# New order of loads, splits and moves in the first three units of a fused convolution and MLP kernel

### What is the reference?

```python
def _attn_ref(x, weight_gen):
    w = weight_gen - np.max(weight_gen, axis=-1, keepdims=True)
    w = np.exp(w)
    w = w / (np.sum(w, axis=-1, keepdims=True) + 1e-09)
    x_pad = np.concatenate([np.zeros((B, pad, D)), x], axis=1)   # pad = 6
    x_unf = x_pad[:, idx, :].reshape(B, S, K, H, group)          # K = 7 rows
    return np.einsum('bshk,bskhg->bshg', w, x_unf).reshape(B, S, D)

def _moe_ref(x, w_in, w_out):
    h = x @ w_in
    g = h * (1.0 / (1.0 + np.exp(-h)))
    return (g @ w_out).astype(np.float32)
```

### What does the change do?

Queues and loads: the pieces of w_in are dealt out anew over the three queues; both halves of w_out are loaded by SyncE's queue, with one semaphore for each half's main and remainder part. ScalarE rounds x ahead of the third piece of w_in, warms the SiLU table ahead of two low parts, and rounds w_out's parts in other places. VectorE splits the hidden chunks of units 0 and 1 in pairs. In unit 2, TensorE puts the two last pairs of the unit before between the slots of its first pair. The lists of ScalarE and VectorE for units 0 to 2 are written out in a new order. Two warming products less are made. In the diff, ScalarE's three lists are condensed to the numbers of the chunks, and the lists of VectorE are cut.

```diff
-    WARM_PRODUCTS = 8
+    WARM_PRODUCTS = 6
 # SyncE
             load_w_in(sp, 0, 0)
-            load_w_in(sp, 2, 0)
+            load_w_in(sp, 1, 1)
             sp.dma_start(x_win[0][:, HALO + TD // 2:], x_lanes[:, TD // 2:TD]).then_inc(x_right_loaded, 16)
             load_w_in(sp, 3, 0)
...
             move_rem(sp, x_high[0], LEFT, first_high_rem_moved)
-            load_w_out(sp, 0)
-            sp.wait_ge(early_low_rem_moved[0], MOVES)
+            sp.wait_ge(first_low_ready, 2)
+            load_w_out(0)
+            load_w_out(1)
             load_x(1, 1)
...
+                        if first:
+                            sp.wait_ge(early_low_rem_moved[1 + half], MOVES)
                         sp.wait_ge(conv_steps, (WIDE + 2, 3 * WIDE + 2)[half] if first else muls_done(t))
                         load_x(t + 2, half)
 # GpSimd
-            for n in range(1, PIECES):
-                load_w_in(pool, n, 1)
+            load_w_in(pool, 2, 0)
+            load_w_in(pool, 2, 1)
+            load_w_in(pool, 3, 1)
...
-                if unit == 0:
-                    load_w_out(pool, 1)
 # TensorE, unit_steps
+                elif unit == 2:
+                    high_part(unit, 0, half, n, moved, slots=slice(0, 1))
                     second_pair(before_unit, before_t, 6, before_n, last_part=before_last)
+                    high_part(unit, 0, half, n, moved, slots=slice(1, SLOTS))
+                    second_pair(before_unit, before_t, 7, before_n, last_part=before_last)
+                    low_part(unit, 0, half, n, moved)
+                    first_pair(unit, 1, half, n, moved)
 # ScalarE
-            act.dma_start(gen[:, first:], gen_lanes[:, first:2 * JH * K]).then_inc(gen_loaded, 16)
+            load_w_in(act, 1, 0, slice(0, 1))
...
-            load_w_in(act, 1, 0)
+            load_w_in(act, 1, 0, slice(1, SLOTS))
+            act.dma_start(gen[:, first:], gen_lanes[:, first:2 * JH * K]).then_inc(gen_loaded, 16)
...
             take_low(1)
-            round_in(2)
             round_first_x(X_MAIN)
             round_first_x(X_REM)
+            round_in(2)
...
             nc.scalar.activation(gen_exp[:, first:], gen_exp[:, first:], ACT.Exp).then_inc(exp_ready, 1)
+            nc.scalar.activation(warm_silu[:, :], sign_cols[:, :], ACT.Silu)
             take_low(4)
             take_low(5)
             round_in(3)
-            nc.scalar.activation(warm_silu[:, :], sign_cols[:, :], ACT.Silu)
...
+            def unit_0():
+                first_hidden 0..3, round_out(0), 4..5, round_out_rem(0), 6..9,
+                round_out(1), round_out_rem(1), 10..11, round_x_part(1, MAIN), round_x_part(1, REM), 12..15
+            def unit_1():
+                hidden 0..11, round_x_part(2, MAIN), round_x_part(2, REM), 12..15, exponentials(1), copy_parts(0)
+            def unit_2():
+                hidden 0..13, round_x_part(3, MAIN), 14, round_x_part(3, REM), 15
 # VectorE
+            def split_two(done, at, n):
+                dve.wait_ge(g_high_ready, done)
+                two = slice(at, at + 2)
+                nc.vector.tensor_tensor(g_low[:, two, n], g_full[:, two, n], g_high[:, two, n].bitcast(F32), ALU.subtract
+                                        ).then_inc(g_low_ready, 2)
...
                 conv_wide(WIDE, 0, RIGHT, 1)
+                conv_wide(WIDE, 0, RIGHT, 2)
+                conv_wide(WIDE, 0, RIGHT, 3)
                 split_in(LOW_PIECE)
+                conv_wide(WIDE, 0, RIGHT, 4)
+                split_out(0)
+                split_first_pair(0)
+                split_first_pair(2)
+                turn_x(1, RIGHT, 2 * WIDE)
+                split_first_pair(4)
+                split_first_pair(6)
+                split_out_rem(0)
+                split_out_rem(1)
+                split_first_pair(8)
+                split_out(1)
+                split_x_part(1, 0, RIGHT, X_MAIN)
+                split_first_pair(10)
+                split_x_part(1, 0, RIGHT, X_REM)
+                split_first_pair(12)
+                dve.wait_ge(x_loaded[1], 16)
+                dve.wait_ge(x_turned_ready, 2 * 2)
+                next_wide(0)
+                next_wide(1)
+                split_first_pair(14)
+                next_wide(2)
+                next_wide(3)
...
+            def unit_2():
+                softmax_sum(1)
+                softmax_scale(1)
+                split_hidden(2, 0, WHOLE)
+                split_hidden(2, 1, WHOLE)
+                conv_op(3, 0, WHOLE, 0, X_FIRST + 16, 2 * SOFTMAX)
+                take_out(0)
+                turn_out(0, 0, None)
+                split_hidden(2, 2, WHOLE)
...
```

More of the change, by code:

```diff
@@ L84, in conv_mlp_program @@
     FIRST_STEPS = 4 * WIDE
[L85 to L97, removed]
     CONV_AT_T2 = [2, 2, 1, 0, 1, 2, 1, 1] + [0] * 8
-    assert NCONV == 2 * K - 1 == sum(NEXT_AT) + sum(CONV_AT) and sum(FIRST_NEXT_WIDE.values()) + sum(WIDE_AT_1) == 2 * WIDE
-    assert NCONV == sum(CONV_AT_T1) == sum(NEXT_AT_T1) + sum(CONV_AT_T2)
+    assert NCONV == 2 * K - 1 == sum(NEXT_AT) + sum(CONV_AT) == 3 + sum(CONV_AT_T2)
     def ops_at(counts, c, start=0):
@@ L184, in conv_mlp_program @@
         w_in_loaded = [[sem(f"w_in_loaded{n}_{r}") for r in range(2)] for n in range(PIECES)]
-        w_out_loaded = [sem(f"w_out_loaded{n}") for n in range(OUT_HALVES)]
+        w_out_main_loaded = [sem(f"w_out_main_loaded{n}") for n in range(OUT_HALVES)]
+        w_out_rem_loaded = [sem(f"w_out_rem_loaded{n}") for n in range(OUT_HALVES)]
         zeros_set = sem("zeros_set")
@@ L242, in load_halo, with load_w_in @@
             queue.dma_start(x_win[0][lane::BATCH_L, 0:HALO], x_lanes[lane - 1::BATCH_L, RUN_D - HALO:]).then_inc(loaded, 16)
-        def load_w_in(queue, n, r):
+        def load_w_in(queue, n, r, slots=slice(0, SLOTS)):
             cols = slice(n * IN_PIECE, (n + 1) * IN_PIECE)
             of = slice(r * (F // 2) + cols.start, r * (F // 2) + cols.stop)
-            for slot, rows in enumerate((w_in_main[ROW_HALVES[r], of], w_in_main[ROW_HALVES[1 - r], of], w_in_rem_rows[:, of])):
+            given = w_in_main[ROW_HALVES[r], of], w_in_main[ROW_HALVES[1 - r], of], w_in_rem_rows[:, of]
+            for slot, rows in list(enumerate(given))[slots]:
                 queue.dma_start(w_in_raw[ROW_HALVES[r], slot, cols], rows).then_inc(w_in_loaded[n][r], 16)
@@ L254, in out_half @@
             return w.rearrange("p (r c) d -> p r c d", r=2)[:, :, n * chunks:(n + 1) * chunks, :]
[L256 to L259, removed]
         def swap(queue, x, n, moved):
@@ L301, in load_gen, with load_w_out @@
                              ).then_inc(gen_loaded, 16)
+            def load_w_out(n):
+                sp.dma_start(out_half(w_out_raw, n), out_half(w_out_main.rearrange("p (c d) -> p c d", c=CH), n)
+                             ).then_inc(w_out_main_loaded[n], 16)
+                sp.dma_start(out_half(w_out_rem_raw, n), out_half(w_out_rem_cols.rearrange("p (c d) -> p c d", c=CH), n)
+                             ).then_inc(w_out_rem_loaded[n], 16)
             def load_x(t, half):
@@ L352, in pair @@
                     n = RIGHT if first and half == 0 else WHOLE
-                    if first and half == 0:
+                    if first:
                         moves(t, half, n, True)
                     if not last:
+                        if first:
+                            sp.wait_ge(early_low_rem_moved[1 + half], MOVES)
                         sp.wait_ge(conv_steps, (WIDE + 2, 3 * WIDE + 2)[half] if first else muls_done(t))
@@ L362, in pair @@
                             load_gen(i + 1)
+                    if not first:
+                        moves(t, half, n, False)
                     if not (first and half == 0):
-                        moves(t, half, n, first)
                         store(t - 1, 1 - half)
@@ L401, in _, with high_part @@
                 move_rem(pool, x, n, early_low_rem_moved[unit])
-                if unit == 0:
-                    load_w_out(pool, 1)
         @block.tensor
         def _(pe):
-            def high_part(unit, p, half, n, moved, free=None):
+            def high_part(unit, p, half, n, moved, free=None, slots=slice(0, SLOTS)):
                 cols = slice(p * P, (p + 1) * P)
@@ L412, in high_part @@
                 xh = x_high[half]
-                pe.wait_ge(g_high_ready, unit * CH + (2 * p - 2) if free is None else free)
-                for slot, x_slot in enumerate(X_SLOTS):
+                if slots.start == 0:
+                    pe.wait_ge(g_high_ready, unit * CH + (2 * p - 2) if free is None else free)
+                for slot, x_slot in list(enumerate(X_SLOTS))[slots]:
                     if p == 0 and slot == 0:
@@ L580, in unit_steps @@
                 before_unit, before_t, before_n, before_last = before
-                high_part(unit, 0, half, n, moved, free=CH if n is RIGHT else None)
-                if unit < EARLY:
+                free = CH if n is RIGHT else None
```

(150 more changed lines are left out.)

### What did one profiled run look like?

The page is one execution under the profiler, slowest core; times in us unless marked ns, Lnnn a source line. Parts: engine busy times, 40 slices in busy tenths (PEclk is TensorE's granted clock), DMA queues, the critical chain, the costliest instruction groups (busy, mean ns, idle before and its releaser), DMA issues.

```text
span 1133.5 us, 24997 instructions
## 1 busy us (share of the span) xinstructions
PE 1119.1 (99%) x10066; PEld 928.9 (82%) x10066; DVE 908.9 (80%) x1343; ACT 661.1 (58%) x1254; POOL 16.0 (1%) x34
## 2 busy tenths in 40 slices
PE   7999999999999999999999999999999999999998
PEld 5988888888888888888888888888888888888886
DVE  8989878887788877878878788887888778788753
ACT  6556556565665656556565565646656565565553
POOL 4100000000000000000000000000000000000000
PEclk9999999999999999999999999999999999999999
DMA  5312122211122211122211222121222112221010
GB/s 176 97 50 71 53 65 71 80 55 59 46 63 79 71 47 49 55 79 71 75 39 52 65 71 79 50 63 39 71 79 71 42 52 57 79 71 43 24 52 15
DMA packets 34982, 71.61 MB, mean 63 GB/s; under 512 B 6240, under 2 KB 10448, under 8 KB 34896
## 3 DMA queue, kind: packets, MB, share of 16 engines
q1 hardware_dynamic: 33152, 66.98, 20.2%
q0 software_dynamic: 1120, 2.66, 0.9%
q10 hardware_dynamic: 624, 0.62, 0.2%
HBM read 24.10 MB, written 12.58 MB: 32 GB/s over the span
## 4 chain that ended last, share of the span: by engine, by line
PE 94%; DVE 2%; DMA 2%; ACT 1%; SPq 0%; ACTq 0%; issue 0%; POOL 0%
PE h_bank L446 15%; PE h_bank L423 15%; PE h_bank L425 15%; PE out_a L460 10%; PE out_a L464 10%; PE out_b L475 10%; PE out_a L462 10%; PE out_b L473 10%; DMA w_out_rem_raw<-in_w_out_rem 1%; DMA w_in_raw<-in_w_in_rem 0%; DVE terms L849 0%; DVE g_low L891 0%; DMA x_low<-x_low 0%; DMA x_high<-x_high 0%; DVE conv L854 0%
## 5 line engine op out<-in xcount | busy, mean ns | idle before, releaser
L639 ACT ACTIVATE g_full<-h_bank 128x512 f32<-128x512 f32 (+1 forms) x512 | 304.8, 595 | 439.1 <-PE h_bank L446 439.1
L891 DVE TENSOR_TENSOR g_low<-g_full,g_high 128x512 fp32r<-128x512 f32 (+1 forms) x512 | 345.4, 676 | 211.1 <-ACT g_high L640 210.9
L640 ACT ACTIVATE g_high<-h_bank 128x512 fp32r<-128x512 f32 (+1 forms) x512 | 306.7, 599 | 0.0
L423 PE MATMUL h_bank<-x_high,w_in_high 64*128 64x512 f32 (+1 forms) x1536 | 296.2, 383 | 0.7 <-DMA x_high<-x_high 0.7
L425 PE MATMUL h_bank<-x_high,w_in_low 64*128 64x512 f32 (+1 forms) x1536 | 296.1, 383 | 0.0
L446 PE MATMUL h_bank<-x_low,w_in_high 64*128 64x512 f32 (+1 forms) x1536 | 214.0, 383 | 0.6 <-DMA x_low<-x_low 0.6
L460 PE MATMUL out_a<-g_high,w_out_high 64*128 64x512 f32 (+1 forms) x1056 | 203.1, 380 | 0.9 <-DVE sum_a L897 0.8
L462 PE MATMUL out_a<-g_high,w_out_low 64*128 64x512 f32 (+1 forms) x1056 | 202.9, 380 | 0.0
L464 PE MATMUL out_a<-g_low,w_out_high 64*128 64x512 f32 (+1 forms) x1056 | 202.9, 380 | 0.0
L473 PE MATMUL out_b<-g_high,w_out_rem 64*128 64x512 f32 (+1 forms) x1056 | 202.4, 380 | 0.0
L475 PE MATMUL out_b<-g_low,w_out_rem 64*128 64x512 f32 (+1 forms) x1056 | 202.4, 380 | 0.0
(11 more groups left out here) (101 smaller groups left out, 488.4 us busy)
## 6 DMA issues: line engine op xcount, KB each, us to landing
x_win<-in_x_lanes SPq DMA_DIRECT2D x31, 528.0 KB, 3.7
x_high<-x_high SPq DMA_DIRECT2D x124, 128.0 KB, 2.9
x_low<-x_low SPq DMA_DIRECT2D x120, 128.0 KB, 3.0
out_lanes<-rows_out SPq DMA_DIRECT2D x31, 384.0 KB, 2.3
gen<-in_gen_lanes SPq DMA_DIRECT2D x15, 224.0 KB, 3.6
w_in_raw<-in_w_in_main POOLq DMA_DIRECT2D x8, 64.0 KB, 3.9
x_high<-x_high SPq DMA_DIRECT2D x8, 64.0 KB, 2.4
x_low<-x_low POOLq DMA_DIRECT2D x8, 64.0 KB, 2.4
```

The source lines that it names most:

```text
L423: nc.tensor.matmul(h[r], w_in_high[rows, slot, cols], xh[rows, x_slot, n], start=slot == 0, stop=False)
L639: nc.scalar.activation(g_full[:, c % G_RING, n], h, ACT.Silu)
L640: nc.scalar.activation(g_high[:, c % G_RING, n], h, ACT.Silu).then_inc(g_high_ready, 1)
L891: nc.vector.tensor_tensor(g_low[:, s, n], g_full[:, s, n], g_high[:, s, n].bitcast(F32), ALU.subtract).then_inc(g_low_ready, 1)
```

### How fast was the old version?

| what | value |
|---|---|
| median of 3 runs | 1135.39 us (1135.09 to 1135.47) |
| the profiled execution's own time | 1135.59 us |
| its span in the trace | 1133.5 us |
| TensorE products (PE) busy | 1119.1 us, 99% |
| VectorE (DVE) busy | 908.9 us, 80% |
| ScalarE (ACT) busy | 661.1 us, 58% |
| GpSimd (POOL) busy | 16.0 us, 1% |
| chain that ended last | PE 94%, DVE 2%, DMA 2%, ACT 1% |

### What did the forecast say?

The prediction took TensorE to bound the kernel after the first units, busy for 99% of the span. Gains of 0.8, 1.2, 0.9 and 1.5 us summed to 4.4 us, giving 1131.0 us, between 1129.0 and 1133.6 us.

### Faster or slower?

Run time stayed within half a per cent, up by 0.26%.

The changed kernel takes 1138.91 us (median of 9 runs, 1137.84 to 1139.44) against 1135.39 us before: slower, at a ratio of 1.0026 with a 95% interval of 1.0018 to 1.0035. The forecast was 1131.0 us. The profiled execution took 1138.91 us; its span is 1136.9 us, against 1133.5 us before.

The account below looks back on a forecast made before the run.

Parts of the forecast that it names:

- the waits of the first 70 us: Start of the forecast: TensorE-bound after the first units, products unchanged from unit 3, so only early waiting or slow running is winnable.
- The rows on which the sum rested: Profile rows before the change: four TensorE waits, 2.7 + 0.8 + 0.7 + 0.6 = 4.8 us, plus clock and engine lines.
- x rounded ahead of w_in's third piece: First matrix's load: moving the 0.84 us rounding of the first x out of the first products' way wins 0.8 us.
- The 2.7 us wait in unit 0: Four chunks first and an earlier table load shorten it; about 1.5 us of waiting left, 1.2 us counted as won.
- The clock after it: 25 to 30 us, granted clock 0.66: a shorter wait may spare about half of 1.7 us, 0.9 us.
- The waits of 0.7 and 0.8 us in unit 2: A pair of products fills the wait for moves; sums taken earlier end the other: 1.5 us won.
- The sum of 4.4 us: Total of the expected gains over the early units, giving about 1131.0 us; the 0.6 us wait was left.
- The forecast's strongest way to a slower kernel: 23 to 37 us: VectorE limits, w_out lands late, repeated 1 to 2 us waits halve the clock; about 1137 us.

### Why was the prediction wrong?

The kernel works in units, the first two of 256 columns and the later ones of 512, and TensorE makes 16 hidden chunks of 128 rows in each. Beside that ScalarE rounds the next unit's x to a high part and VectorE splits off the low part, both in a main part and a remainder, and DMAs then move them. The main cause of the slower time is that the new lists for the third unit (unit 2) bring the next unit's x too late. Before, both engines took the two parts back to back. Now ScalarE rounded the remainder only after hidden chunk 14, VectorE split it only after chunk 15, and so the last moves for the fourth unit were issued at 89.77 us, 1.3 us later than before, while TensorE, which had gained in the first units, arrived 3.6 us earlier. TensorE stood there for 3.6 us in two recorded waits and then ran at half clock until about 98.6 us; 7.0 us were lost, a lead of 3.60 us turned into a lag of 3.41 us. With the two roundings side by side and the two splits directly behind the turn, and nothing else altered, the kernel took 1134.15 us, a little faster than the kernel before beside it (1135.60 us; ratio 0.9988, 0.9979 to 0.9998).

The step that failed is where the forecast starts: the change alters no product in the fourth unit (unit 3) and later, so only the waits of the first 70 us count. A loss behind them was put at nothing. The products did not change, but the lists that feed them did, and those of unit 2 make the x of unit 3. The rows on which the sum rested showed only waits that the kernel before had. A wait that it did not have, because its moves came just in time, was in none of them. Before, the last move was issued by 89.71 us and the product that needs it stood at about 92.5 us. From the end of the last issue to the product that waits for it 2.2 us passed in the changed kernel (90.89 to 93.12 us), and 2.6 us where both engines took the remainder early (88.30 to 90.90 us). By these the kernel before had 0.2 to 0.5 us to spare, an estimate, against a lead of 3.6 us.

The terms of the sum, one by one:

- x rounded ahead of w_in's third piece, 0.8 us expected: the rounding moved from 13.06 to 12.31 us, but little of that reached TensorE. With all that changed ahead of its wait in unit 0, its lead there was 0.25 us (21.74 instead of 21.99 us). Too large.
- The 2.7 us wait in unit 0, 1.2 us gain expected: the wait is 0.96 us, and the lead after it 1.94 us (23.22 instead of 25.16 us), a gain of 1.7 us. Right in kind, a little small.
- The clock after it, half of 1.7 us expected: the granted clock was 1.00 in 25 to 30 us instead of 0.66, and at the first of the sums the lead was 3.42 us (25.70 instead of 29.12 us). So 1.5 us came. What that is worth at the end is another matter: of the 31 executions of the kernel before that ran beside the experiments, nine show a mean granted clock of 1.000, and their median is 1135.58 us against 1135.80 us of the others. The order of the kernel before seems to have lost most of such a lead again further on; no trace of those nine is there to show where.
- The waits of 0.7 and 0.8 us in unit 2, 1.5 us expected: both went, but a new wait of 1.57 us took their place. ScalarE's list puts the exponentials, the copies of unit 1's sums and a table load (57.62 to 58.90 us) ahead of unit 2's first chunk, and TensorE waited until 61.03 us for the banks of unit 2's first two chunks. From the first of the sums to the end of unit 2 the lead grew by 0.2 us only. The term is about zero.
- The sum of 4.4 us against a lead of 3.60 us at the end of unit 2: close, but by luck. Two terms were too large, by 0.6 and 1.3 us, and two too small, by 0.5 and 0.6 us.

The forecast's strongest way to a slower kernel was VectorE's list and late w_out loads between 23 and 37 us, with waits of 1 to 2 us and a halved clock after each. The mechanism, waits of that length followed by half clock, was near, but the place was wrong by 50 us, and ScalarE did not wait for w_out at all. That its 1137 us lie near the measured time is luck.

The loss splits in two by the runs. With zero products in the two waits and every move as late as in the changed kernel, the clock held, the kernel took 1136.43 us and 2.7 us came back; the halved clock is that much. With the remainder rounded and split early, 5.0 us came back. The 2 us that are still lost in the first pair of unit 3 are put down to SyncE's four pairs of issues in a row, 5.0 us from first to last; that was read from the trace and not tried by a run of its own. With the remainder's rounding alone moved ahead the kernel took 1137.82 us, and the low part's moves came as late as ever, so ScalarE's list alone was not enough. VectorE's splits were not moved alone, so how much of the 5.0 us is theirs is open. Where the waits were filled with the sums of unit 2, the kernel took 1136.71 us: the lead ran into the next wait, 2.2 us, for VectorE to take the sums.

### What carries over to other kernels?

When TensorE is brought forward in one stage, look for the first stage behind it whose inputs had arrived with little slack, and compare that slack with the lead; a view of waits shows only inputs that were already late. An operation that feeds a chain of DMAs should not stand in an in-order list behind one that waits for TensorE: here the order of a few such lines was worth 5 us. And short waits of a busy TensorE may cost nearly twice their length when the clock falls behind them (3.6 us of recorded waits, 7.0 us lost), so several small waits close together deserve more care than their sum suggests.

### What did the runs show of the hardware?

In the changed kernel the granted clock fell to 0.50 at about 91.9 us, in the second of two waits of 1.99 and 1.63 us with only the products of 90.10 to 91.49 us between them, and stayed there until about 98.6 us; it held through single waits of 0.96 and 1.57 us in the same execution. Products of zeros in place of these two waits held it at 1.00. It also fell after single waits: of 2.65 us in the kernel before, at about 25.4 us, and of 2.18 us where the sums were drawn forward, at 103.3 us. That did not come in every execution: in 9 of 31 and in 3 of 10 of them the mean over the span was 1.000. Issuing a pair of 128 KB moves kept SyncE busy for 1.1 to 1.2 us in the changed kernel, so four pairs on one queue, one behind the other, are a chain of 5.0 us (83.32 to 88.30 us with both lists reordered).
